# Attention followed by two MLPs on one core: another order of the operations in the head

### What does this kernel compute?

```python
def _attn_ref(q, k, v):                       # 2 batches, 8 heads, 768 positions, 64 wide
    k_sum = k.reshape(B, H, nb, block, D).max(axis=3)      # blocks of 32 keys
    v_sum = v.reshape(B, H, nb, block, D).mean(axis=3)
    scores_l = scale * np.matmul(q, k.transpose(0, 1, 3, 2))
    mask_l = np.abs(pos[:, None] - pos[None, :]) < window  # window 16
    scores_s = scale * np.einsum('bhsd,bhnd->bhsn', q, k_sum) + np.log(block)
    scores_all = np.concatenate([np.where(mask_l, scores_l, -1000000000.0), scores_s], axis=-1)
    a = softmax(scores_all)
    return np.matmul(a, np.concatenate([v, v_sum], axis=2))

def _moe_ref(x, w_gate, w_val, w_out, rms_g):  # 1536 tokens, 512 -> 1536 -> 512
    rms = np.sqrt(np.mean(x * x, axis=-1, keepdims=True) + 1e-06)
    xn = x / rms * rms_g
    g = xn @ w_gate
    return (g * (1.0 / (1.0 + np.exp(-g))) * (xn @ w_val) @ w_out)

def _moe2_ref(x, w_in, w_out):                 # 512 -> 2048 -> 512
    h = x @ w_in
    return ((h - np.tanh(h)) @ w_out)
```

### What was edited?

GpSimd takes the inverse root of tile T-2 behind the subtraction of tile T, where it took that of tile T-1. On ScalarE and the vector engine the splits of the first two weight tiles come later. TensorE puts `scores(1)` ahead of a transposition, and the first two `gate` projections among the operations of the last tile; its transpositions of the last two tiles of x stand further apart. Both engines that follow are reordered to suit. In the load queue the block rows of batch 1 come behind three of its six query tiles, where they came behind all six.

```diff
--- before.py
+++ after.py
@@ -407,11 +407,13 @@
                     load_values(3 + t // 2)
                 sp.dma_start(kn[:, t, :].rearrange("p (h d) -> p h d", h=H),
                              k_v[1, t * P:(t + 1) * P]).then_inc(k1_in[t], 16)
-            for t in range(TPB):
+            for t in range(3):
                 load_q(TPB + t)
             sp.wait_ge(means_mm, 1)
             for hf in range(2):
                 sp.dma_start(blk[:, hf, :], v_b[1, hf]).then_inc(blk_in, 16)
+            for t in range(3, TPB):
+                load_q(TPB + t)
             for m in range(2):
                 load_z(m)
             for i in range(J1 // 2):
@@ -521,10 +523,11 @@
             for T in range(TPB):
                 centre(T, 0)
                 centre(T, 1)
+                if T >= 2:
+                    inverse_rms(T - 2)
                 if T + 2 < TPB:
                     move_windows(T + 2)
-                if T >= 1:
-                    inverse_rms(T - 1)
+            inverse_rms(TPB - 2)
             inverse_rms(TPB - 1)
             pool.wait_ge(blk_in, 32)
             add_blocks()
@@ -725,7 +728,9 @@
                 if pos >= 2:
                     pe.wait_ge(x_bank_free, pos - 1)
                 else:
-                    pe.wait_ge(shifted, 2 * TPB)
+                    pe.wait_ge(shifted, 2 * TPB - 1 + pos)
+                if pos == 0:
+                    pe.wait_ge(xT_lo_done, TPB // 2)
                 project(XB[pos % 2][:, 0:NB], x_hi, x_lo, n % 2, g, b).then_inc(up_mm, 1)
 
             def val(g, j, b):
@@ -895,26 +900,29 @@
             transpose_q(1)
             scores_in_place()
             block_sums()
+            scores(1)
             transpose_q(2)
             for T in range(TPB):
-                if T + 1 < TPB:
+                if 2 <= T + 1 < TPB:
                     scores(T + 1)
                 if T + 3 < TPB:
                     transpose_q(T + 3)
+                if T == TPB - 1:
+                    gate(0, 0, 0)
                 transpose_probs(T, 0)
                 transpose_probs(T, 1)
                 if T >= 2:
                     transpose_x(T - 2)
+                if T == TPB - 1:
+                    gate(0, 1, 0)
                 weigh_values(T, 0)
                 weigh_values(T, 1)
-            gate(0, 0, 0)
+            val(0, 0, 0)
             transpose_x(TPB - 2)
-            val(0, 0, 0)
-            transpose_x(TPB - 1)
-            gate(0, 1, 0)
+            val(0, 1, 0)
             transpose_k1(0)
             transpose_k1(1)
-            val(0, 1, 0)
+            transpose_x(TPB - 1)
             transpose_k1(2)
             transpose_q1(0)
             pe.wait_ge(xT_lo_done, TPB)
@@ -1174,8 +1182,6 @@
             copy_q(3)
             for slot in (1, 2):
                 means(vw_early[:, slot], TX).then_inc(means_act, 1)
-            split_x(0)
-            split_y(0)
             for T in range(1, TPB):
                 if T >= 3:
                     xT_high(T - 3)
@@ -1185,20 +1191,23 @@
                 copy_probs(T, 1)
                 if T + 3 < TPB:
                     copy_q(T + 3)
-                if T == TPB - 1:
-                    xT_high(T - 2)
                 square(T - 1)
-                if T == TPB - 2:
+                if T == 2:
+                    split_x(0)
+                if T == 3:
+                    split_y(0)
+                if T == 4:
                     split_x(1)
-                    split_y(1)
+            xT_high(TPB - 3)
+            tanh_half(0, 0, 0)
+            split_y(1)
+            tanh_half(0, 1, 0)
             square(TPB - 1)
-            tanh_half(0, 0, 0)
             xT_high(TPB - 2)
-            xT_high(TPB - 1)
             high_h(0, 0, 0)
-            tanh_half(0, 1, 0)
             copy_k1(0)
             copy_k1(1)
+            xT_high(TPB - 1)
             high_h(0, 1, 0)
             copy_k1(2)
             tanh_half(0, 0, 1)
@@ -1541,27 +1550,32 @@
             shift(0, 1)
             for T in range(1, TPB):
                 shift(T, 0)
+                if T == TPB - 1:
+                    xT_low(T - 3)
                 shift(T, 1)
-                if T >= 3:
+                if 3 <= T < TPB - 1:
                     xT_low(T - 3)
+                normalise(T - 1)
                 if T >= 2:
                     scale_x(T - 2)
-                if T == 1:
+                if T == 3:
                     split_x(0)
+                if T == 4:
                     split_y(0)
-                normalise(T - 1)
-            xT_low(TPB - 3)
             split_x(1)
+            gated(0, 0, 0)
+            split_y(1)
             normalise(TPB - 1)
             scale_x(TPB - 2)
-            split_y(1)
-            gated(0, 0, 0)
+            xT_low(TPB - 3)
+            gated(0, 1, 0)
+            product(0, 0, 0)
             scale_x(TPB - 1)
             xT_low(TPB - 2)
-            product(0, 0, 0)
+            low_h(0, 0, 0)
+            product(0, 1, 0)
             xT_low(TPB - 1)
-            low_h(0, 0, 0)
-            half(0, 1, 0)
+            low_h(0, 1, 0)
             copy_q1(0)
             gated(0, 0, 1)
             copy_q1(1)
```

### What did one profiled run look like?

The page is one execution under the profiler, slowest core; times in us unless marked ns, Lnnn a source line. Parts: engine busy times, 40 slices in busy tenths (PEclk is TensorE's granted clock), DMA queues, the critical chain, the costliest instruction groups (busy, mean ns, idle before and its releaser), DMA issues.

```text
span 650.8 us, 10662 instructions
## 1 busy us (share of the span) xinstructions
PE 630.6 (97%) x4086; PEld 588.5 (90%) x4086; DVE 387.9 (60%) x643; ACT 290.3 (45%) x564; POOL 123.2 (19%) x174
## 2 busy tenths in 40 slices
PE   8787989999999999999999999999999999999997
PEld 8566989999999998998998899999999989899886
DVE  2687577567653458866664455555534398666643
ACT  3655434544434336655554433333233266555532
POOL 3553541112201113322220000000100033222200
PEclk9978999999999999999999999999999999999999
DMA  9996623213302131222212322221304012222102
GB/s 254 212 191 159 156 68 90 48 43 90 90 25 73 49 114 40 78 85 74 75 56 65 113 65 65 66 64 49 98 27 117 20 48 82 81 75 71 35 2 97
DMA packets 101178, 53.91 MB, mean 83 GB/s; under 512 B 39880, under 2 KB 95176, under 8 KB 100936
## 3 DMA queue, kind: packets, MB, share of 16 engines
q1 hardware_dynamic: 99400, 50.08, 29.7%
q10 hardware_dynamic: 1728, 3.15, 1.3%
HBM read 50.07 MB, written 3.15 MB: 82 GB/s over the span
## 4 chain that ended last, share of the span: by engine, by line
PE 87%; DMA 3%; ACT 3%; POOL 2%; SPq 2%; DVE 1%; issue 1%; POOLq 0%; DVEq 0%
PE bank L711 15%; PE bank L713 15%; PE bank L712 15%; PE bank L817 7%; PE bank L816 7%; PE bank L815 7%; PE bank L769 6%; PE bank L773 6%; PE bank L771 6%; DMA blk<-in_v_dram 3%; POOL blk L505 2%; PE bank L572 1%; PE bank L695 1%; SPq L386 1%; PE bank L675 1%; PE bank L646 1%
## 5 line engine op out<-in xcount | busy, mean ns | idle before, releaser
L1389 DVE TENSOR_TENSOR h_lo<-pd,h_hi 128x384 fp32r<-128x384 f32 x112 | 67.5, 604 | 39.3 <-ACT h_hi L1070 25.0
L817 PE MATMUL bank<-y_hi,h_lo 128*128 128x512 f32 x192 | 75.5, 393 | 0.0
L816 PE MATMUL bank<-y_lo,h_hi 128*128 128x512 f32 x192 | 75.4, 393 | 0.0
L815 PE MATMUL bank<-y_hi,h_hi 128*128 128x512 f32 x192 | 75.3, 392 | 0.0
L558 POOL TENSOR_TENSOR ws_raw<-x_raw 128x256 f32<-128x256 f32 x16 | 12.1, 754 | 325.2 <-DMA x_raw<-in_moe_w_in_dram 145.3
L711 PE MATMUL bank<-xT_hi,x_hi 128*128 128x384 f32 x192 | 66.2, 345 | 0.0
L711 PE MATMUL bank<-xT_hi,y_hi 128*128 128x384 f32 x192 | 66.1, 344 | 0.0
L711 PE MATMUL bank<-h_hi,z_hi 128*128 128x384 f32 x192 | 64.9, 338 | 0.0
L713 PE MATMUL bank<-h_hi,z_lo 128*128 128x384 f32 x192 | 64.5, 336 | 0.0
L712 PE MATMUL bank<-h_lo,z_hi 128*128 128x384 f32 x192 | 64.5, 336 | 0.0
L713 PE MATMUL bank<-xT_hi,x_lo 128*128 128x384 f32 x192 | 64.4, 335 | 0.0
(11 more groups left out here) (139 smaller groups left out, 1467.8 us busy)
## 6 DMA issues: line engine op xcount, KB each, us to landing
x_raw<-in_moe_w_in_dram SPq DMA_DIRECT2D x32, 256.0 KB, 3.7
y_raw<-in_moe_w_out_dram SPq DMA_DIRECT2D x32, 256.0 KB, 2.8
x_raw<-in_moe_w_gate_dram SPq DMA_DIRECT2D x24, 256.0 KB, 3.1
y_raw<-in_moe_w_val_dram SPq DMA_DIRECT2D x24, 256.0 KB, 3.2
z_raw<-in_moe_w_out_dram SPq DMA_DIRECT2D x16, 384.0 KB, 3.3
qn<-in_q_dram SPq DMA_DIRECT2D x12, 256.0 KB, 6.0
out_dram<-stage ACTq DMA_DIRECT2D x12, 256.0 KB, 2.0
vw_early<-in_v_dram SPq DMA_DIRECT2D x12, 192.0 KB, 5.1
```

Of the source, the lines that this page charges most:

```text
L815: nc.tensor.matmul(AB[t][:], a_hi, w_hi, start=begins, stop=False, skip_group_check=True)
L816: nc.tensor.matmul(AB[t][:], a_hi, w_lo, start=False, stop=False, skip_group_check=True)
L817: last = nc.tensor.matmul(AB[t][:], a_lo, w_hi, start=False, stop=ends, skip_group_check=True)
L1389: nc.vector.tensor_tensor(dst, full, high.bitcast(f32), ALU.subtract).then_inc(done, 1)
```

### How long did it take before?

| what | us |
|---|---|
| median of 3 runs (lowest, highest) | 652.51 (652.16, 653.65) |
| profiled execution, its span | 652.57, 650.8 |
| busy of the span: PE, DVE, ACT, POOL | 630.59, 387.91, 290.30, 123.22 |
| 41 to 47 us: PE, DVE, ACT, POOL busy | 3.85, 5.39, 2.98, 3.92 (granted clock 0.72) |
| 53 to 60 us: PE, DVE, ACT, POOL busy | 4.35, 4.14, 5.06, 3.01 (granted clock 0.79) |
| 82.5 to 86 us: PE, DVE, ACT, POOL busy | 1.63, 3.50, 0.00, 3.34 |
| exponentials of tiles 2, 3, 4, 5 begin at | 36.33, 42.75, 49.12, 55.04 |
| first `gate` projection | 60.09 to 62.46 |
| block rows: first add, last add begin at | 73.12, 83.96 |
| idle time of PE before `gather_sums` | 1.87 |

### What did the forecast say?

The prediction took TensorE, dense behind the head but for a 1.87 us gap, as the bound, provided the block sums keep up; their path, the shorter gain, set 652.5 - 5.6 = 646.9 us, range 644.5 to 649.7.

### Faster or slower?

Run time stayed within half a per cent, down by 0.41%.

| | median us (runs) | lowest to highest | profiled execution, span |
|---|---|---|---|
| before | 652.12 (7) | 651.62 to 653.65 | 652.57, 650.8 |
| after | 649.77 (7) | 648.70 to 651.19 | 648.70, 647.0 |

The ratio is 0.9959, with a 95% interval of 0.9943 to 0.9975: faster by 0.41%, 2.7 us of 652.12. The prediction had a gain of 5.6 us and a range up to 649.7; the median lies at its upper edge, 0.07 us outside. The profiled execution is the fastest of the seven after, so its trace shows 3.8 us of span where the medians show 2.4.

What follows compares the result with a forecast made beforehand.

Steps and rivals of the forecast that it cites:

- Block sums 5.6 us sooner, the gather at about 79 us.: Block rows start 4.5 us sooner plus one or two, transfer and adds keep their length; gather from 84.61 to about 79.
- TensorE reaches it 6.6 us sooner, and its wait there becomes somewhat longer.: TensorE up to the block sums: 3.3 exponentials + 4.8 projections in gaps - 1.5 delayed last weighing = 6.6 us sooner.
- The inverse root behind the next subtraction gives the time of GpSimd's wait, then the vector engine sets the pace.: Head: about 2 us per step leave GpSimd's wait; vector engine, busy over 5 of 6.4 us, limits; last exponentials gain 3.3.
- The shorter of the two paths sets the sum.: At the gather: of TensorE's 6.6 us and the block sums' 5.6 us, the smaller gain, 5.6, sets the kernel's time.
- The strongest way to the other side: rows that share the rings land no sooner.: Load queue: block rows gain nothing, projection and low clock delay the last tile's transposed row; 653.5 us, chance of slower 0.03.

### Why was the prediction only half right in size?

The forecast was 646.9 us, a gain of 5.6, with a range of 644.5 to 649.7; measured were 649.77 us, just outside, and 2.7 us by the ratio. The direction held, and so did the account of which engine waits for which in the head. What failed was a term that the sum did not have: what the moved loads do to the loads behind them. A second term was missing too, TensorE's clock in the head, and it went the other way.

The main cause of the outcome. The block rows are the loaded rows of values that GpSimd adds up and TensorE gathers as block sums. The change brought that gather from 84.61 to 78.02 us, 6.59 us sooner, and then 2.8 of these were lost again behind it: three new waits of TensorE (1.00, 0.45 and 0.55 us) make most of it, and 0.7 us are products that took longer. The two transfers of the block rows hold the load queue until they have landed. Before, four other loads had been issued behind them by then; now three query tiles were, and those four loads came first when the queue moved again. So the next x weight tile was issued at 70.19 us in place of 73.07, only 2.9 us sooner, and ScalarE, which takes its operations in order, stood 3.74 us in front of it with the key copies, maxima and query copies behind. With that pair of tiles loaded first the kernel took 646.09 us (ratio to the kernel before 0.9912, a gain of 5.7), its gather still at 78.05, and the waits behind it were gone. Moving the split of the x tile behind the key copies instead, with the loads as they were, gave 651.52 us: the next projection then waited 3.00 us for the tile.

Point by point:

- "Block sums 5.6 us sooner, the gather at about 79 us." It came at 78.02, and the first add at 66.57 instead of 73.12. Right in kind, 1 us short: the rows were issued 5.2 us sooner, about as counted, but the transfer, taken as unchanged, was 1.4 us shorter (20.4 us from issue to first add in place of 21.8).
- "TensorE reaches it 6.6 us sooner, and its wait there becomes somewhat longer." It was there at 77.0 us, 5.7 sooner than the 82.7 of before, and waited 1.01 us where it had waited 1.87: the wait became shorter. The term is near in size, but partly by luck. It was counted as idle time alone, and without the wait at the gather the idle time in front of it fell by only 2.4 us; the other 3.3 are the same 734 instructions at a mean granted clock of 1.00 in place of 0.94 (busy 65.30 us in place of 68.61). The last weighing, for one, took 1.15 us where it had taken 2.00.
- "The inverse root behind the next subtraction gives the time of GpSimd's wait, then the vector engine sets the pace." Right: GpSimd's wait was for the vector engine's maxima afterwards. The last tile's exponentials began at 49.85 us instead of 55.04, 5.2 sooner, where 3.3 were counted; but the second half of them came 4.1 sooner and the last weighing, behind a projection, only 1.7 sooner (56.45 against 58.16).
- "The shorter of the two paths sets the sum." This is the step that failed. It took the gather as the last place where the paths meet, and carried its lead to the end unchanged; the loads behind the block rows were in no term. Of 6.59 us there, 5.26 were left at the next scores and 3.8 at the end of the profiled execution.
- "The strongest way to the other side: rows that share the rings land no sooner." Their first add came 6.55 us sooner. The loads behind them paid.
- The clock also differs from one execution to the next. The seven executions after took 648.70 to 651.19 us at mean granted clocks of 1.000 to 0.994, and the one in the profile is the fastest. The profile's 3.8 us therefore overstate the median's 2.4. What chooses between these clocks from one execution to the next was not tried.

What the change consists of, by runs. With the loads put back as they were, the head's new order alone took 652.87 us, a ratio of 1.0009: TensorE came early and waited 6.87 us for the block sums, and found its clock at half behind that. The loads alone, on the old head, took 650.68 us (0.998). Together 649.77. The head is worth its time only where the loads keep up: with the block rows moved up and the third weight pair loaded first the old head took 650.21 us (0.9966) and the new one 646.09 (0.9912), on two chips. Every part of the head counts by the medians: put back one at a time with the loads repaired, inverse root, splits and first projections cost 2.2, 1.8 and 3.6 us by medians of one chip, though the ratios' intervals overlap. The reference of 645.20 us is a kernel with all parts and two further small moves, which did nothing by the trace. Of the 5.1 us by which the gather came later with the projections put back, 3.1 were slower products (mean clock 0.96 for 1.00) and 2.0 idle time.

### What carries over to other kernels?

When a load is moved up in a queue, list the loads behind it until the next one that an in-order engine needs, and check when that one is issued, not only when the moved one lands. A lead at one meeting point is a lead at the end only if every operand behind it comes earlier by as much. Work that fills a gap of TensorE can be worth more than the gap, since the products behind a wait may run at the lower clock: count the busy time of the same instructions before and after, and not the idle time alone. Before reordering around a slow transfer, look at the DMA share while it runs: here cutting two transfers into eight, each over more engines, gave about as much again (649.77 to 646.87 us) as its place in the queue had (652.87 to 649.77).

### What did the runs show of the hardware?

A transfer on few engines held the load queue for all loads behind it: with the two transfers of 0.77 MB under way the third load behind them took 17.41 us to issue, at a DMA share of 0.26. With eight transfers of 0.19 MB the queue was still held, but for less: the three query loads behind took 10.56 us to issue.

The vector engine and GpSimd seem to slow each other down. The scaling of x (L1377 before, L1386 after) takes nearly twice as long beside GpSimd's subtraction, and two subtractions take 2.38 us beside it where one without it takes 0.99. Timelines of DVE and of POOL, before:

```profile
41.88 1.38 DVE L1377 SCALAR_TENSOR_TENSOR xn<-xn,rrms,g_bc 128x512 f32<-128x512 f32 x1
```

```profile
41.72 2.38 POOL L475 TENSOR_TENSOR sm<-sm,mx 128x480 f32<-128x480 f32 x2
```

DVE after, where the subtraction is over by then:

```profile
46.14 0.75 DVE L1386 SCALAR_TENSOR_TENSOR xn<-xn,rrms,g_bc 128x512 f32<-128x512 f32 x1 [0.38 <-POOL rrms L488]
```

That is 0.6 us of a step of about 6 that the new order freed without having been counted. That the overlap is the reason was read from the traces and not tried by itself.

A wait of TensorE can cost beyond its length: after 6.87 us of it the same gather took 1.90 us instead of 1.05, at a granted clock of 0.50. In the old head the clock fell behind shorter waits too: behind one of 2.35 us for the last tile's exponentials the weighing took 2.00 us instead of 1.15. The table by stage, before:

```profile
57.50:60.50 3.00, 3.00 (x37) 2.54 (x36) 1.58 (x5) 1.71 (x4) 0.78 (x2) 0.50 0.26 106
```
